# Gate preparation of a gated linear attention two slots deep, with double-buffered real gates

**Profile.** The page is one execution under the profiler, slowest core; times in us unless marked ns, Lnnn a source line. Parts: engine busy times, 40 slices in busy tenths (PEclk is TensorE's granted clock), DMA queues, the critical chain, the costliest instruction groups (busy, mean ns, idle before and its releaser), DMA issues. The chain is left out here.

```text
span 1064.1 us, 15795 instructions
## 1 busy us (share of the span) xinstructions
PE 917.3 (86%) x5728; PEld 811.1 (76%) x5728; DVE 682.2 (64%) x1421; ACT 378.8 (36%) x756; POOL 144.2 (14%) x142
## 2 busy tenths in 40 slices
PE   1437896999799979979997999799799993699998
PEld 1326785988698778869886888688698882699997
DVE  5945697587578847956885787579632104567672
ACT  5533124324342342343342424423222213346460
POOL 1000021011101201110111012011101354010101
PEclk9865698999899989999998999899999996699999
DMA  9353323051314213230513051201314422475640
GB/s 237 93 110 121 69 59 67 16 141 31 67 40 119 64 27 85 81 75 15 135 38 67 16 141 43 48 23 54 80 46 164 144 77 76 161 245 195 237 159 24
DMA packets 56801, 98.19 MB, mean 92 GB/s; under 512 B 8375, under 2 KB 48457, under 8 KB 56721
## 3 DMA queue, kind: packets, MB, share of 16 engines
q1 hardware_dynamic: 40480, 73.93, 25.1%
q10 hardware_dynamic: 13680, 18.68, 6.3%
q0 software_dynamic: 2560, 4.51, 1.1%
HBM read 79.96 MB, written 15.77 MB: 90 GB/s over the span
## 5 line engine op out<-in xcount | busy, mean ns | idle before, releaser
L1167 POOL TENSOR_TENSOR s_gsb<-s_asb,s_bsb 128x384 f32<-128x384 f32 x96 | 100.1, 1043 | 758.7 <-ACT s_bsb L623 758.7
L359 PE MATMUL ps<-s_wo,s_gsb 128*128 128x384 f32 x576 | 200.7, 487 | 0.0
L359 PEld LDWEIGHTS ps<-s_wo,s_gsb 128*128 128x128 f32 x576 | 106.3, 190 | 53.0 <-POOL s_gsb L1167 0.3
L387 PE MATMUL ps<-s_qk 48*128 48x128 f32 x384 | 46.3, 322 | 65.7 <-DMA s_gim<-s_gim 56.0
L387 PEld LDWEIGHTS ps<-s_qk 48*128 48x128 f32 x384 | 33.0, 210 | 77.3 <-DMA s_gim<-s_gim 57.6
L623 ACT COPY s_asb<-ps 128x384 f32<-128x384 f32 x96 | 46.0, 479 | 127.6 <-PE ps L345 126.1
L345 PE MATMUL ps<-s_xh,s_wah 128*128 128x384 f32 x288 | 83.4, 400 | 3.1 <-ACT s_asb L623 1.9
L623 ACT COPY s_bsb<-ps 128x384 f32<-128x384 f32 x96 | 46.1, 480 | 76.4 <-PE ps L345 76.3
L345 PE MATMUL ps<-s_xh,s_wbh 128*128 128x384 f32 x288 | 69.5, 351 | 0.0
L345 PE MATMUL ps<-s_xl,s_wah 128*128 128x384 f32 x288 | 68.8, 349 | 0.0
L345 PE MATMUL ps<-s_xh,s_wal 128*128 128x384 f32 x288 | 68.3, 347 | 0.0
(11 more groups left out here) (221 smaller groups left out, 1972.2 us busy)
## 6 DMA issues: line engine op xcount, KB each, us to landing
s_wo<-in_w_out ACTq DMA_DIRECT2D x95, 192.0 KB, 2.4
s_tp<-in_w SPq DMA_DIRECT2D x8, 1536.0 KB, 6.8
s_gim<-in_w SPq DMA_DIRECT2D x8, 1536.0 KB, 7.1
s_vt<-in_v_t SPq DMA_DIRECT2D x8, 576.0 KB, 5.6
out_rows<-s_x SPq DMA_DIRECT2D x21, 192.0 KB, 2.2
s_gre<-in_are_t SPq DMA_DIRECT2D x16, 216.0 KB, 3.6
s_gim<-in_aim_t SPq DMA_DIRECT2D x16, 216.0 KB, 3.3
s_qk<-in_k_t SPq DMA_DIRECT2D x16, 216.0 KB, 3.8
```

The costliest lines, as they stand in the source:

```text
L359: mm = pe.matmul(ps[:, DOWN + t, 0:DM], gsb[:, n % 2, t * P:(t + 1) * P], wo[:, f % WO_BUFS], start=(f == 0), stop=(f == NF1 - 1))
L387: mm = pe.matmul(ps[:, SC + v, pr * CH:(pr + 1) * CH], lanes(kf, pr, j, v), lanes(qf, pr, j, v), start=(c == 0), stop=(c == 1))
L1167: pool.tensor_tensor(gsb[:, x % 2], asb[:, x % 2], bsb[:, x % 2], ALU.mult).then_inc(s["g_ready"], 1)
```

**Old kernel.**

- time, median of 3 runs: 1066.75 us (1065.49 to 1069.16)
- profiled execution: its time, its span: 1065.89 us, 1064.1 us
- TensorE matmul busy: 917.3 us, 86%
- VectorE busy: 682.2 us, 64%
- ScalarE busy: 378.8 us, 36%
- GpSimd busy: 144.2 us, 14%
- mean granted TensorE clock: 0.917

**Task.**

```python
def _attn_ref(q, k, v, a_re, a_im):                     # (4, 8, 768, 48)
    mag = np.sqrt(a_re * a_re + a_im * a_im)
    scale = np.minimum(mag, 0.999) / (mag + 1e-06)
    a_re_n, a_im_n = (a_re * scale, a_im * scale)
    for t in range(S):
        ar, ai = (a_re_n[:, :, t, :, None], a_im_n[:, :, t, :, None])
        new_re = ar * S_re - ai * S_im
        new_im = ar * S_im + ai * S_re
        kv = np.einsum('bhd,bhe->bhde', k[:, :, t], v[:, :, t])
        S_re, S_im = (new_re + kv, new_im)
        y[:, :, t] = np.einsum('bhd,bhde->bhe', q[:, :, t], S_re)

def reference(**kwargs):
    x = _attn_ref(...)                                  # as (3072, 384)
    x = (x @ w_a) * (x @ w_b) @ w_out                   # d_ff = 1536
    return _moe2_ref(x, ...)                            # 8 experts, d_ff = 1024
```

**Change tried.** The real gates get two buffers (`gre`), so that those of slot u+2 can be loaded in slot u; the scratch that this costs (`m12`) goes into columns of `tp` that the preparation does not use. In slot u ScalarE makes the squares and the root of slot u+2 in the last four column blocks, and VectorE its magnitude and two of three Newton steps at its end. The rest of the preparation of slot u+1 is cut into pieces, which VectorE runs between the attention steps; ScalarE's second squares and inverses move from the last column blocks (n = 8, 9) to n = 5 to 7. The start prepares the first part of slot 1 too, loads keys, queries and small tables after the weights, and splits all weights before the second squares.

```diff
-        gre = sb("gre", [P, COLS])
-        m12 = sb("m12", [P, 2, 2, MCOLS])
+        gre = sb("gre", [P, 2, DC])
+        m12 = tp[:, :, DC:].rearrange("p x (c n) -> p x c n", c=2)
...
-            def load_real(u):
-
-                if not isinstance(u, int) or u > 0:
-                    sp.wait_ge(s["re_free"], GRP * u)
-                load_dense(gre, are_t, u, s["ld_re"])
+            def load_real(u, par):
+
+                if not isinstance(u, int) or u > 1:
+                    sp.wait_ge(s["re_free"], GRP * (u - 1))
+                load_dense(gre[:, par], are_t, u, s["ld_re"][par])
...
+            load_gates(0, 0)
+            load_real(0, 0)
+            sp.dma_start(con[:], consts).then_inc(s["ld_const"], 16)
             for n in range(len(stages)):
                 load_part(n)
+            load_keys(0, 0)
+            load_queries(0, 0)
             load_gates(1, 1)
+            load_real(1, 1)
             for n in range(len(stages), 8):
                 load_part(n)
+            sp.dma_start(wr[:], w9.rearrange("(k p) f -> p k f", p=P)).then_inc(s["ld_w"], 16)
+            sp.dma_start(ids[:], token_ids).then_inc(s["ld_ids"], 16)
+            sp.dma_start(wo[:, 0], w_out[0:P]).then_inc(s["ld_wo"][0], 16)
+            sp.wait_ge(s["pads_ready"], 2)
+            move_totals(0)
+            move_last_pair(0, 0)
             sp.wait_ge(s["w_turned"], 8)
             load_keys(1, 1)
             load_queries(1, 1)
...
                     load_gates(u + 2, par)
                     load_keys(u + 2, par)
+                    load_real(u + 2, par)
                     sp.wait_ge(s["y_ready"], CU * (u + 1))
                     load_queries(u + 2, par)
...
-            def squares(w, par):
-                act.wait_ge(s["ld_gate"][par], 32 * (w - par) + 64)
-                act.wait_ge(s["ld_re"], 64 * (w + 1))
-                for i, x in enumerate(PARTS):
-                    if not isinstance(w, int) or w >= 1:
-                        act.wait_ge(s["q_made"], 2 * GRP * (w - 1) + 2 * i + 2)
-                        act.wait_ge(s["k_made"], 2 * GRP * (w - 1) + 2 * i + 2)
-                    act.activation(tp[:, 0, x], gre[:, x], ACT.Square).then_inc(s["sq1"], 1)
-                    act.activation(tp[:, 1, x], gim[:, par, 1, x], ACT.Square).then_inc(s["sq1"], 1)
+            def squares(w, par, i):
+
+                x = PARTS[i]
+                if i == 0:
+                    act.wait_ge(s["ld_gate"][par], 32 * (w - par) + 64)
+                    act.wait_ge(s["ld_re"][par], 32 * (w - par) + 64)
+                if not isinstance(w, int) or w >= 1:
+                    act.wait_ge(s["q_made"], 2 * GRP * (w - 1) + 2 * i + 2)
+                    act.wait_ge(s["k_made"], 2 * GRP * (w - 1) + 2 * i + 2)
+                act.activation(tp[:, 0, x], gre[:, par, x], ACT.Square).then_inc(s["sq1"], 1)
+                act.activation(tp[:, 1, x], gim[:, par, 1, x], ACT.Square).then_inc(s["sq1"], 1)
...
-                prep(squares)
-                prep(root, 0)
+                        part(u + 1, 1 - par, i)
+
+                def ahead(part, i):
+                    if has_next:
+                        part(u + 2, par, i)
+
                 if has_att:
                     keys(0, 0)
                 gate(0, 0)
+                prep(inverse, 0)
                 if has_att:
                     keys(0, 1)
                 gate(0, 1)
+                prep(inverse, 1)
                 if has_att:
                     values(0)
-                prep(root, 1)
-                if has_att:
                     high_part(0)
+                prep(inverse, 2)
                 gate(1, 0)
-                prep(root, 2)
 
                 if has_att:
                     keys(1, 0)
-                prep(inverse, 0)
                 gate(1, 1)
                 if has_att:
                     keys(1, 1)
                     values(1)
-                prep(inverse, 1)
                 gate(2, 0)
                 if has_att:
                     high_part(1)
-                prep(inverse, 2)
                 gate(2, 1)
 
                 if has_att:
@@ -717,21 +716,36 @@
                     rows_out()
                 for n in range(LEAD, NF1):
                     gate(n, 0)
-                    if n == NF1 - 4:
+                    if n == LEAD + 1:
                         prep(squares2, 0)
+                    if n == LEAD + 2:
+                        prep(squares2, 2)
+                    if n == LEAD + 3:
+                        prep(inverse2, 1)
+                    if n == NF1 - 3:
+                        ahead(squares, 1)
+                    if n == NF1 - 2:
+                        ahead(root, 0)
                     gate(n, 1)
                     t = n - LEAD - 1
                     if has_last and 1 <= t <= CU:
                         logits(t - 1)
                     if has_last and 0 <= t < CU:
                         turned(t)
+                    if n == LEAD + 1:
+                        prep(squares2, 1)
+                    if n == LEAD + 2:
+                        prep(inverse2, 0)
+                    if n == LEAD + 3:
+                        prep(inverse2, 2)
                     if n == NF1 - 4:
-                        prep(squares2, 1)
-                        prep(inverse2, 0)
-                        prep(squares2, 2)
+                        ahead(squares, 0)
                     if n == NF1 - 3:
-                        prep(inverse2, 1)
-                        prep(inverse2, 2)
+                        ahead(squares, 2)
+                    if n == NF1 - 2:
+                        ahead(root, 1)
+                    if n == NF1 - 1:
+                        ahead(root, 2)
...
-            squares(0, 0)
+            for i in range(GRP):
+                squares(0, 0, i)
             for i in range(GRP):
                 root(0, 0, i)
             act.wait_ge(s["ld_const"], 16)
             for i in range(GRP):
                 inverse(0, 0, i)
             act.activation(minus[:], ident, ACT.Copy, scale=-1.0)
-            weights_of(0, 6)
+            weights_of(0, 8)
             for i in range(GRP):
                 squares2(0, 0, i)
             for i in range(GRP):
                 inverse2(0, 0, i)
-            weights_of(6, 8)
+            for i in range(GRP):
+                squares(1, 1, i)
+            for i in range(GRP):
+                root(1, 1, i)
...
-                magnitude()
                 masked(0)
-                newton(0)
+                prep("newton", 2)
+                prep("scale", 0)
                 added(0)
                 state(0)
                 low_part(0)
-                newton(1)
-                newton(2)
+                prep("scale", 1)
                 masked(1)
-                scale(0)
+                prep("scale", 2)
+                prep("scaled")
                 added(1)
                 state(1)
+                prep("first_gates")
+                prep("pair_products")
                 low_part(1)
-                scale(1)
-                scale(2)
                 masked(2)
-                scaled()
+                prep("pair_sums")
                 added(2)
-                if not static or u < NU - 1:
-                    blocks(lambda: low_part(2))
-                else:
-                    low_part(2)
-                spreads()
+                prep("next_pairs", 1)
+                prep("next_pairs", 2)
+                low_part(2)
+                prep("next_pairs", 3)
+                prep("block_totals")
+                prep("carry")
+                prep("spreads")
                 state(2)
-                last()
+                prep("last")
+                ahead("magnitude")
+                ahead("newton", 0)
+                ahead("newton", 1)
...
+            second = preparation(1, 1)
+            second["magnitude"]()
+            for i in range(2):
+                second["newton"](i)
```

More of the change, by code:

```diff
@@ L55 @@
 NOWHERE = 1 << 20
-MCOLS = max(NBLK, PAIRS * D)
+assert max(NBLK, PAIRS * D) == (COLS - DC) // 2
 WO_BUFS = 3
@@ L124, in gated_attention @@
         wst = sb("wst", [P, 2, PAIRS, D])
-        zm = m12[:].rearrange("p x c n -> p (x c) n")[:, :, 0:PAIRS * D]\
-            .rearrange("p (x c) (a e) -> p x c a e", x=2, a=PAIRS)
+        zm = m12.rearrange("p x c (a e) -> p x c a e", a=PAIRS)
         ysb = sb("ysb", [P, DM])
@@ L140, in gated_attention @@
         ident = con[:, C_ID:C_ID + P]
-        r_d, r_e, r_oh, r_tot, r_inc, r_exc, r_low, r_one = (gre[:, x * NT * E:(x + 1) * NT * E] for x in range(8))
+        r_d, r_e, r_oh, r_tot, r_inc, r_exc, r_low, r_one = (gre[:].rearrange("p x c -> p (x c)")[:, x * NT * E:(x + 1) * NT * E] for x in range(8))
         r_mx, r_do, r_off, r_gate, r_slot = (sb(f"t{x}", [P, NT])[:] for x in range(5))
@@ L235, in move_last_pair @@
                 move_pair(gim[:, par, 0], s["moved"])
[L237 to L244, removed]
             def load_part(n):
@@ L259, in _ @@
```

(75 more changed lines are left out.)

**Effect.** The edit saved 6.0% of the run time.

The changed kernel takes 1003.78 us, the median of four runs (1002.37 to 1006.0), against 1067.67 us in four runs of the kernel before beside it: a ratio of 0.9404, 95% interval 0.9381 to 0.9426. The prediction was 1022 us, in a range of 1000 to 1048 us. The profiled execution spans 1002.1 us, 62.0 us less than before; the mean granted clock is 0.939 (0.917 before), TensorE's share of busy time 90% (86%).

The account below looks back on a forecast made before the run. Outside start and tail TensorE was taken to set the time, held up once per slot. Gaps of 45 us and clock of 16 us gave at most about 60 us; less some 15 us, the forecast was 1022 us, range 1000 to 1048.

Parts of the forecast that it names:

- the moves of the fourth pair hold TensorE: Score matmuls at slot changes: their largest wait was for the fourth head pair's moves, 56.0 us in eight waits.
- VectorE's lateness holds the moves: At slot ends: the moves wait for the next gates' preparation, which VectorE, 9.54 us busy of 10, ends last.
- The size of the gaps: Seven slot changes: gaps of 6 to 7 us each, 45 us, and lower clock of 2.3 us each, 16 us.
- the whole bound: Upper bound on the gain from gaps and clock at seven slot changes: about 60 us.
- 15 us were taken off: ScalarE's early second squares: block products two or three microseconds late hold back PSUM copies and TensorE, costing some 15 us.
- The start was counted as nothing: Before slot 0: nine vector and fifteen ScalarE operations more, but moves and weight loads issued earlier; nothing either way.
- nine vector operations (5 us): Three sums and two parts' refinement, about 0.56 us each, go to the slot before.
- The rival: Load theory of the buffers-alone run: ScalarE's 44.8 us load waits delayed preparation; some 40 us return; no chance given.

**Why the prediction was right, and what was off.**

**The main cause: the vector work behind a slot's last attention step was cut from 46 us to between 33 and 36.** The kernel after takes 1003.78 us against 1067.67. Before, VectorE ran the products of the gates in pairs and blocks (the block products), their spreading and the query and key factors behind the last attention step for which it waits, and only then could DMA finish moving the fourth head pair to its place. TensorE reaches the scores of the next slot 44.6 us after that step, so it stood still at each of seven slot changes. Now 8.3 us of the block products run between the attention steps, where VectorE had waited (324.64 to 332.93 us in one slot before). The stretch also has less waiting in it, 0.4 to 1.7 us in place of 1.7 to 5.2, mostly for ScalarE's second squares, which now stand earlier; no run parts these two shares. The moves land before TensorE asks for them: 56.0 us of waits for them became 6.4 us, all of it at the start. The experiments tie the time to this stretch. With the second buffer and the early load alone it stayed 46.2 to 46.6 us, and the kernel took 1066.97 us. With the two-slot depth, but the block products and ScalarE's second squares as late as before or later, it was 46.3 to 49.4 us, and the kernel took 1070.4 us. With the new order one slot deep it was 33.1 to 36.4 us, and the kernel took 1027.56 us. The last 23 us, between this and 1003.78 us, are not of this stretch, which is equally long in both; they are taken up below.

**That the moves of the fourth pair hold TensorE, and that VectorE's lateness holds the moves: right.** In seven slot changes TensorE waited 41.9 us for the moves and 5.4 us for the last products. Both are gone with the shorter stretch, and were back where it was long (40.7 and 9.0 us with the depth but without the pieces).

**The size of the gaps: nearly right.** The prediction gave seven gaps of 6 to 7 us and 2.3 us of lower clock at each, some 60 us at most. Measured: six slot periods fell from 97.75 to 89.34 us, 8.4 us each (50.4 us), and the first slot change gave 7.8 us: 58.2 us for the seven. Nearly the whole bound was reached. In the six periods TensorE's idle time fell by 5.7 us each (40.2 to 6.0 us in all) and its busy time by 2.7 us each (546.29 to 530.02 us, at a mean granted clock of 0.95 and 1.00). The 2.7 us are what the one slot change read beforehand had shown; for the 2.3 us that went into the sum no row was given.

**The step that was wrong: 15 us were taken off because a ScalarE that waits would hold TensorE.** The prediction was that the second squares, placed early in ScalarE's order, meet block products that are two or three microseconds late, and that this holds back the copies of TensorE's results out of PSUM. The first half is right: ScalarE waits 48.4 us there, 24 times, 2.0 us each. The second half is not: TensorE's waits for the two copies around these squares are 0.6 and 0.2 us in the whole execution, and in the six slot periods it is idle 6.0 us in all, 5.1 us of it for an attention step of VectorE. The likely reason is the kernel's order: the squares stand between two copies, and TensorE has other matmuls to do before it needs the same PSUM bank again. With the squares one column block later these waits of ScalarE fell to 4.3 us, and the kernel took 1012.07 us, no less; that run moved half of the waiting elsewhere, so the proof is in TensorE's own waits. Without these 15 us the same sum gives about 1007 us; with them it gave 1022 us, which is why the measured time lies near the lower end of the range.

**The start was counted as nothing and gave about 5 us.** The last attention transpose of slot 0 starts at 124.20 us in place of 129.48 us. The traces point to the moves of slot 0: before, they were issued from 73.88 us on, behind the loads of slot 1, and TensorE waited 14.06 us for them; now they are issued from 64.80 us on, and it waits 6.45 us. No run changed the start alone, but the wait was 14.6 us in the run that kept the old order of loads (the buffers alone) and 6.2 us in one that had the new (one slot deep).

**The two-slot depth is worth about 23 us, but only with the new order.** With it undone and the order kept, the kernel took 1027.56 us. The prediction credited it with nine vector operations (5 us) that leave the slot. The trace of that run shows another price: with squares and roots back at the slot's start, ScalarE was 9.14 us busy of 10 there, the copies of the turned keys came late, and TensorE waited 17.9 us for them in place of 2.2; its busy time was 9.4 us longer as well (913.0 against 903.6 us). That is 15.7 and 9.4 us, 25.1 us together, where the spans differ by 24.4 us. A busy ScalarE did hold TensorE back, at a place where the prediction had not looked. With the depth, but the block products behind the attention steps, there was no gain at all (1070.4 us).

**The rival, that the load of the real gates into a single buffer came too late, is out.** ScalarE waited 44.8 us for it in the kernel before. With two buffers and the early load alone, that fell to 12.7 us, and the kernel took 1066.97 us (ratio 0.9988).

**What to carry to other kernels.**

Where an engine is not full and still ends last, look for the last outside step that its work has to stand behind, and measure what comes after it, against the time until the fed engine needs the result. Here that stretch, and neither VectorE's busy time nor how early its first piece began, decided when the next slot could start. Move pieces from behind that step into the engine's waits before it. A wait in an engine's order need not cost the engine that it feeds, if that one has other work until then: judge it by the waits of the fed engine, not by those of the waiting one.

**What had not been expected.**

Starting work a slot earlier bought nothing by itself: with 5 us of vector work less in the attention steps, but the block products still behind them, the time was 1070.4 us against 1068.73 in the kernel before beside it. VectorE's waits between the attention steps took up the room (4.92 us ahead of one step in place of 2.35). And 48.4 us of waits on ScalarE cost TensorE under 1 us, while with the work made ahead put back at the slot's start the same engine's squares and roots cost it 17.9 us of waits.
